# Transposed keys stored with the nine neighbours 512 bytes apart

**Profile.** One profiled execution on the slowest core, in us unless ns is written; L12 is line 12 of the kernel. 1 busy time (PEld: TensorE's weight loads), 2 busy tenths in 40 slices (PEclk: granted clock), 3 DMA queues, 4 the chain that ended last, 5 costly groups with the idle time before them and its releaser, 6 DMA issues.

```text
span 1917.1 us, 40875 instructions
## 1 busy us (share of the span) xinstructions
PE 1835.8 (96%) x11631; PEld 1495.7 (78%) x11632; DVE 546.3 (28%) x1196; ACT 498.0 (26%) x904; POOL 855.5 (45%) x842
## 2 busy tenths in 40 slices
PE   6999779999999999999999999999899999999997
PEld 4777567888888888888888888866788888788886
DVE  3565772222222222222222222212422222222221
ACT  2444342222222222222222222223222222122221
POOL 1457147264462633626427263151277637716210
PEclk8999989999999999999999999998799999999999
DMA  7886704243342432424325243154034323413100
GB/s 217 220 248 202 277 12 111 54 93 81 65 105 36 108 66 55 115 40 93 82 38 127 38 108 65 22 155 148 18 112 122 104 79 107 138 40 104 41 28 6
DMA packets 95721, 185.86 MB, mean 97 GB/s; under 512 B 23020, under 2 KB 25068, under 8 KB 95664
## 3 DMA queue, kind: packets, MB, share of 16 engines
q1 hardware_dynamic: 59760, 106.34, 18.6%
q0 software_dynamic: 24672, 58.75, 15.3%
q10 hardware_dynamic: 11232, 19.99, 3.2%
HBM read 138.23 MB, written 52.30 MB: 99 GB/s over the span
## 4 chain that ended last, share of the span: by engine, by line
PE 89%; DVE 3%; issue 2%; DMA 2%; POOL 1%; SPq 1%; ACT 1%; ACTq 0%; POOLq 0%; DVEq 0%
PE psQ L1204 12%; PE psQ L1206 12%; PE psS L1206 12%; PE psS L1205 12%; PE psS L1204 12%; PE psQ L1205 12%; PE psT L1233 5%; PE psX L1195 3%; PE psO L1145 2%; PE psT L1089 1%; PE psO L1273 1%; PE psS L1174 1%; PE psS L1103 1%; PE psT L1043 1%; PE psQ L1120 1%
## 5 line engine op out<-in xcount | busy, mean ns | idle before, releaser
L1204 PE MATMUL psQ<-W,hh 128*128 x976 | 393.3, 403 | 4.9 <-DVE hl L943 3.7
L1204 PE MATMUL psS<-W,xh 128*128 x976 | 391.8, 401 | 6.4 <-DVE xl L924 5.8
L1206 PE MATMUL psS<-W,xl 128*128 x976 | 383.9, 393 | 0.0
L1205 PE MATMUL psS<-W,xh 128*128 x976 | 383.2, 393 | 0.0
L1206 PE MATMUL psQ<-W,hl 128*128 x976 | 382.8, 392 | 0.0
L1205 PE MATMUL psQ<-W,hh 128*128 x976 | 380.9, 390 | 0.0
L522 POOL DMA_INDIRECT x<-y,scol x79 | 126.0, 1595 | 513.7 <-ACT y L687 256.9
L943 DVE TENSOR_TENSOR hl<-psT,hh 128x512 fp32r<-128x512 f32 x244 | 157.2, 686 | 629.0 <-ACT hh L701 629.0
L464 POOL TENSOR_TENSOR W<-raw,W 128x512 f32 x256 | 326.6, 1286 | 0.0
L687 ACT ACTIVATE y<-psQ,w_all 128x512 f32<-128x512 f32 x122 | 83.9, 688 | 618.1 <-PE psQ L1206 618.1
L1204 PEld LDWEIGHTS psS<-W,xh 128*128 128x128 f32 x976 | 184.6, 189 | 43.6 <-issue 7.9
(11 more groups left out here) (180 smaller groups left out, 1763.9 us busy)
## 6 DMA issues: line engine op xcount, KB each, us to landing
raw<-in_moe_w_dram SPq DMA_DIRECT2D x256, 256.0 KB, 2.7
ring<-in_k_dram SPq DMA_DIRECT2D x12, 768.0 KB, 6.9
ring<-in_v_dram SPq DMA_DIRECT2D x12, 768.0 KB, 12.2
x<-zeros SPq DMA_DIRECT2D x36, 256.0 KB, 2.9
x2t<-x ACTq DMA_DIRECT2D x36, 256.0 KB, 4.0
x<-xa ACTq DMA_DIRECT2D x16, 512.0 KB, 4.4
qb<-in_q_dram SPq DMA_DIRECT2D x6, 1024.0 KB, 19.0
xg<-x,gcol POOLq DMA_INDIRECT x122, 4.1
```

The source lines that it names most:

```text
L1204: pe.matmul(o, a, hi, start=(c == 0), stop=False)
L1205: pe.matmul(o, a, lo, start=False, stop=False)
L1206: last = pe.matmul(o, b_, hi, start=False, stop=(c == count - 1))
```

**Starting point.**

| What | Value |
|---|---|
| time, median of 3 | 1912.39 us (1912.3 to 1915.65) |
| the profiled execution's own time | 1918.84 us |
| its span in the trace | 1917.1 us |
| mean granted TensorE clock in it | 0.974 of full speed |
| TensorE products (PE) busy | 1835.8 us, 96% of the span |
| ScalarE (ACT) busy | 498.0 us, 26% |
| VectorE (DVE) busy | 546.3 us, 28% |
| chain of work that ended last | PE 89%, DVE 3%, issue 2%, DMA 2% |

**Task.**

```python
# q, k, v: (8 batches, 8 heads, 576 positions, 64), float32
k_p = k.reshape(B, H, Sp, pool, D).mean(axis=3)          # Sp = 72, pool = 8
v_p = v.reshape(B, H, Sp, pool, D).mean(axis=3)
scores = scale * np.matmul(q, k_p.transpose(0, 1, 3, 2)) # 576 x 72 for each head
scores = scores - np.max(scores, axis=-1, keepdims=True)
attn = np.exp(scores)
attn = attn / (np.sum(attn, axis=-1, keepdims=True) + 1e-09)
x = np.matmul(attn, v_p)                                 # then the two expert layers
```

**Patch.**

`kd` is laid out as (pair slot, nine, 128) in place of (pair slot, 128, nine). ScalarE's copy then writes 384 elements in one run, where it wrote each element 36 bytes from the one before. The moving operand of the score products reads nine elements 512 bytes apart, then steps 4 bytes and reads the next nine, where it read 72 elements in one run. The order of the 72 scores in PSUM is as it was.

```diff
-        kd = put("kd", [P, 2, P, GRP])
+        kd = put("kd", [P, 2, GRP, P])
...
-                act.copy(kd[:, g % 2, :, t * CUT:(t + 1) * CUT].rearrange("p x n -> p n x"),
-                         bank[:, 0:CUT * P].rearrange("p (n x) -> p n x", x=P)).then_inc(kT_ready, 1)
+                act.copy(kd[:, g % 2, t * CUT:(t + 1) * CUT, :].rearrange("p n x -> p (n x)"), bank[:, 0:CUT * P]
+                         ).then_inc(kT_ready, 1)
...
-                            t = pe.matmul(psS[top:end, a, c * SP:(c + 1) * SP], qT[low:high, (i + 3) % 2, c, top:end],
-                                          kd[low:high, pair % 2, at:at + SP // GRP, :].rearrange("p s n -> p (s n)"),
+                            t = pe.matmul(psS[top:end, a, c * SP:(c + 1) * SP].rearrange("p (s n) -> p s n", n=GRP), qT[low:high, (i + 3) % 2, c, top:end],
+                                          kd[low:high, pair % 2, :, at:at + SP // GRP].rearrange("p n s -> p s n"),
                                           start=True, stop=True)
```

**Effect.** Slower: a run takes 1.0% more time than it did.

| What | Before | After |
|---|---|---|
| time, median (runs) | 1914.02 us (4) | 1933.68 us (4) |
| lowest to highest | 1912.3 to 1917.39 us | 1932.78 to 1935.84 us |
| ratio, 95% interval | | 1.0105 [1.009, 1.012] |
| span of the profiled execution | 1917.1 us | 1931.3 us |
| mean granted TensorE clock | 0.974 | 0.976 |

A forecast was written before the change was run, and what follows sets the result against it. The prediction took TensorE to bound the attention stage: 18 us lost to scattered fetches in the score products, 0 to 1 us gained from ScalarE's shorter copies. It forecast 1930 us, in a range of 1911 to 1955.

The forecast's parts named there:

- The copy of the keys: ScalarE's copy falls from 870 to some 440 ns, about 5 us over twelve copies, of which 0 to 1 us counts.
- The price of a scattered column: In the score products, scattered fetches cost TensorE 0.9 to 1.1 ns more a column, 19 to 23 us over 36 tiles.
- Twice the price: In the score products, two products reading the same partitions might share one fetch path, making the cost about twice as large.
- A few tiles wait anyway: In the attention, a few of the 36 tiles wait for loads anyway, so 18 us is taken of 19 to 23.

**Why the prediction was right in its direction and near in its size.**

Forecast: 1930 us (1911 to 1955), slower, because TensorE is the bound in the attention and would pay for fetching scattered elements. Measured: 1933.7 us. The main cause is shown: the 32 score products of a tile (128 rows of queries; there are 36 tiles), whose moving operand has each element 512 bytes from the last, went from 0.66 to 1.42 us of TensorE's time. With the new layout and the new copy kept, but read in runs of eight neighbours, they took 0.66 us and the kernel the time of before (ratio 1.0002 [0.9987, 1.0017]); with the old layout and copy kept, and only the read strided by 36 bytes, they took 1.20 us and the kernel 1927.2 us (1.0068 [1.0043, 1.0094]).

*The copy of the keys: spared 0.43 us twelve times, worth 0 to 1 us.* Right. It fell from 870 to 485 ns, 0.39 us each, and the kernel with only this faster copy shows no gain, within some 3 us. ScalarE was busy for about half of the stage, and no trace shows an engine waiting for this copy.

*The price of a scattered column: 0.9 to 1.1 ns, from what ScalarE's and VectorE's scattered accesses cost.* Right in size for a scattered element as such: the 32 products go to four quarters of the array, which makes eight steps of 72 columns, and from 0.66 to 1.20 us are 0.54 us, 0.94 ns a column, at 36 bytes; 516 bytes and 16 bytes cost the same. That another engine's price fits TensorE is a finding of these runs and was an assumption before them; nothing here shows why it should. Too small for this layout: at 512 bytes the tile pays 0.76 us, 1.32 ns a column, where 0.52 to 0.63 us were forecast. The extra 0.21 us went away when the nine neighbours were set 516 bytes apart (1.21 us a tile, 1928.0 us). None of the rows that the forecast was worked out from had an access at 512 bytes, so nothing there priced it.

*Twice the price if two products that read the same partitions share one fetch path.* Each pays its own price: when one product of each two read in a run, half of the products took 222 to 274 ns, as in runs of eight, the other half some 300, and the tile 1.15 us. Added prices would have made 1.04. What went away was about the extra of 512 bytes, with which a product takes 345 ns.

*A few tiles wait anyway, so 18 us of the 19 to 23.* The term was too small: 36 times 0.76 are 27.4 us, and 19.7 were lost between the medians, so some 8 were given back, where 1 to 5 were allowed. The two errors nearly cancelled; the forecast came nearer than its terms deserved. Where time was given back can be read by setting the trace of the changed kernel beside that of the kernel with the same layout and copy, read in runs of eight. Between these two executions the spans differ by 21.4 us, so 6.0 were given back. In a plain tile nothing is. The chain of the kernel in runs of eight, from one tile's scores to the next:

```profile
105.51 0.66 PE psS L1103 x32
106.17 0.59 PE psQ L1120 x4
106.76 0.05 issue
106.81 0.38 PE psO L1043
107.19 1.29 PE psO L1145 x32
108.48 0.54 PE psT L1043 x2
109.01 0.87 PE psT L1089 x8
109.89 0.66 PE psS L1103 x32
```

and that of the changed kernel:

```profile
106.01 1.43 PE psS L1103 x32
107.44 0.58 PE psQ L1120 x4
108.02 0.43 PE psO L1043 x2
108.45 1.29 PE psO L1145 x32
109.74 0.54 PE psT L1043 x2
110.28 0.87 PE psT L1089 x8
111.15 1.41 PE psS L1103 x26
```

A tile goes round in 4.38 us there and in 5.14 here: 0.76 more, the whole price, every other piece as long as it was. What was given back must lie where TensorE had been waiting. The products with the values, first and last start, first in runs of eight, then in the changed kernel:

```profile
L1145 PE MATMUL psO<-vp,pT x1152: 231/233/397, 45.9 to 216.7; 72*64 72x81 f32 x192
```

```profile
L1145 PE MATMUL psO<-vp,pT x1152: 230/233/397, 45.6 to 237.6; 72*64 72x81 f32 x192
```

The first of them begins at the same time in both, within 0.3 us, because it waits for the values; the scores of the first three tiles come before it, and their price is hidden. The last one begins 20.9 us later, nearly the whole loss. From the first score product to the first product with the values, and from there to the first one of the last tile, TensorE (start and end, length, busy, products; clock; DMA share; GB/s) had these gaps in runs of eight:

```profile
26.51:45.88 19.37, 14.19 (x178) 0.76 0.47 160
45.88:215.53 169.65, 161.74 (x2863) 0.99 0.79 240
```

and these in the changed kernel:

```profile
26.09:45.60 19.51, 16.34 (x181) 0.80 0.47 153
45.60:236.52 190.92, 188.74 (x2896) 0.98 0.77 235
```

TensorE is idle for 5.2 and 7.9 us in the one and for 3.2 and 2.2 in the other, 7.7 us less. Some 2.7 of these are no waits: the trace in runs of eight lacks 36 of the dummy products, and each leaves a small hole (the 0.05 us in the chain above). The other 5 us are waits that the longer products filled, 2.0 before the values come and 3.0 after. Two thirds of the 3.0 are pauses of 0.92 and 1.11 us, at 95.6 and 139.9 us in runs of eight, for which the profile shows no cause; the kernel before has them too (1.31 and 2.20 us), the changed kernel does not. Another half a microsecond comes from the clock: the first tile's products ran at the 1.2 GHz level in runs of eight (1.24 us, granted clock 0.50) and at nearly full clock in the changed kernel (1.48 us, 0.99), so their price was 0.24 us there and not 0.76. This accounts for 5.5 of the 6.0 us; it is read from two traces and not isolated by a run. The kernels that read elements 16, 36 and 516 bytes apart fit it: their price is some 0.54 us times 36, 19.4 us, and by their medians those with 36 and 516 bytes lost 14.3 and 15.1 (12 to 13 by their ratios), the single execution with 16 bytes 16.4.

**What to carry to other kernels.**

Before moving a stride from one side of a buffer to the other, count how often each side runs and which engine is the bound: here a write that happens twelve times on a half-idle engine was made fast, and 1,152 reads by the engine that sets the time were made slow. Where a layout scatters single float32 elements, other engines' scattered accesses in the same profile gave a fair first price here, 1 ns an element, in this one case. A distance of 512 bytes wants a price of its own, or one element of padding; 8 and 16 bytes, powers of two as well, showed no such extra. If the order of the columns is free, read them in runs: runs of eight with jumps of 512 bytes cost nothing that could be seen.

**What was not expected of the hardware.**

- The moving operand of float32 products (64 rows, 72 columns, four quarters of the array at work) may take every second element freely (0.68 us a tile, 0.66 in one run); every fourth costs 1.19 us, and 36 and 516 bytes no more than that (1.20 and 1.21).
- Exactly 512 bytes between elements cost 1.42 us, 0.21 us more than 516. The extra was absent when only one of each two products was so strided: those took some 300 ns and not 345, and the ones beside them, read in a run, kept their 222 to 274 ns. Why is open.
